# Half of the sequence delivered in reverse order by the attention itself, instead of by a trip through DRAM

## The diff under test

- The queries of chunks 3, 4 and 5 are laid out backward on the way in: chunk 3 gets the queries 512 down to 385, chunk 4 640 down to 513, chunk 5 a zero query (there is no token 768) and then 767 down to 641. Their outputs go to tiles 5, 4 and 3 of `x_sb` (`tile_of`). The mask for their keys is `j < C - i`, so `gram_mask` becomes two masks (256 KB in place of 128).
- Token 384 would be row 0 of tile 3, and its query belongs to chunk 3. Its product with the state is computed apart (`middle`): in steps 6 and 7, for each of two `g`, four matmuls of one weight column (`q_row`) with 96 columns of the state, into row 0 of bank `pb[g]`; ACT copies one row of 384 into `x_sb`. Tile 3 is set to zero by POOL at the start, and in steps 10 and 11 the output of chunk 5 is added to it by DVE at the place where `new_state` stood.
- In steps 10 and 11 nothing updates the state any more: the eight products of `update` and the two adds of `new_state` are left out, and so are the gated keys of POOL (steps 8 and 9). ACT's output copy is replaced there by DVE's add. In step 11 `old_values` waits for that add.
- `mirror_x`, `x_rows`, `x_mem`, `load_x`, `next_x` and POOL's copies back to `x_sb` are gone; `g`, `h` and the turning read and write `x_sb` itself.

```diff
+def tile_of(c):
+    return c if c < NC // 2 else NC + NC // 2 - 1 - c
+def query_order():
+    forward = np.arange(HALF).reshape(-1, C)
+    backward = C * np.arange(NC // 2 + 1, NC + 1)[:, None] - np.arange(C)[None, :]
+    return np.concatenate([forward, backward]).reshape(-1)
...
 SP, attention
-            sp.dma_start(gram_mask[:], cst["c_gram"]).then_inc(s_const, 16)
+            sp.dma_start(gram_mask[:].rearrange("p a n -> p (a n)"), cst["c_gram"]).then_inc(s_const, 16)
...
+            sp.dma_start(q_row[:].rearrange("p b a -> p (b a)"), q_mid).then_inc(s_q_row, 16)
             mirror_u(sp, mem)
...
-            for n in range(NC - 1):
-                for g in range(2):
-                    sp.wait_ge(s_y[g], NC + n + 1)
-                mirror_x(sp, mem, x_sb, n)
 POOL
+            nc.gpsimd.memset(x_sb[:, last_tile:last_tile + B * DM], 0.0).then_inc(s_blank, 1)
...
                 def gated_keys():
-                    if not prep:
+                    if not prep or pp // 2 == NC - 1:
 DVE
+                def output(g):
+                    if not chain or it < NC - 1:
+                        return
+                    if s == NPAIR - 2:
+                        dve.wait_ge(s_mid_out[g], 2)
+                    x = x_part_of(x_sb, it, 2 * par + g)
+                    nc.vector.tensor_tensor(x, product(5, g), x, ALU.add).then_inc(s_y[g], 1)
                 def new_state(g):
...
+                    if it == NC - 1:
+                        output(g)
+                        return
 ACT
                 def output(g):
...
+                    if it == NC - 1:
+                        return
+                def middle(g):
+                    if it != NC // 2:
+                        return
+                    act.wait_ge(s_blank, 1)
+                    act.wait_ge(s_mid[g], par + 1)
+                    nc.scalar.copy(x_part_of(x_sb, NC - 1, 2 * par + g)[0:1],
+                                   pb[g][0:1].rearrange("p (h d) -> p h d", h=H)[:, :, 0:D]).then_inc(s_mid_out[g], 1)
...
                 high(0, 0)
+                middle(0)
+                middle(1)
                 x_part(2, 0, 0)
 PE
                 def old_values(g):
-                    if s > 0:
+                    if s == NPAIR - 1:
+                        pe.wait_ge(s_y[g], s)
+                    elif s > 0:
                         pe.wait_ge(s_state[g], s)
+                def middle(g):
+                    if it != NC // 2:
+                        return
+                    pe.wait_ge(s_q_row, 16)
+                    pe.wait_ge(s_state[g], s - 1)
+                    pe.wait_ge(s_first_t[g], pp)
+                    pe.wait_ge(s_ntc[g], pp)
+                    for p in range(HP):
+                        last = nc.tensor.matmul(
+                            pb[g][0:1, C * p:C * p + C].rearrange("p (o d) -> p o d", d=DP)[:, :, 0:D],
+                            q_row[:, 2 * par + g, p:p + 1], state[:, 2 * par + g, p], start=True, stop=True)
+                    last.then_inc(s_mid[g], 1)
                 def update(g):
-                    if not chain:
+                    if not chain or it == NC - 1:
                 def keys(g):
...
+                    if it == NC // 2:
+                        pe.wait_ge(s_mid_out[g], par + 1)
...
                 x_part(1, 0, 1)
+                middle(0)
+                middle(1)
                 solve(1, 0)
 layers
-            sp.wait_ge(s_spill, 16 * (U_MOVES + sum(X_MOVES[:-1])))
-            load_x(0)
+            sp.wait_ge(s_spill, 32)
...
-            mirror_x(sp, side, x_sb, len(X_MOVES) - 1)
...
-            for n in range(B):
-                pool.wait_ge(s_sfree, USE["h", n, ST - 1] + 1)
-                nc.gpsimd.tensor_copy(x_tiles(n), x_now[:]).then_inc(s_keep, 1)
...
-                    nc.vector.tensor_tensor(x_now[:, item[2]], bank_of(item)[:, 0:DM], x_now[:, item[2]],
-                                            ALU.add).then_inc(s_sfree, 1)
+                    xt = x_at(n, item[2])
+                    nc.vector.tensor_tensor(xt, bank_of(item)[:, 0:DM], xt, ALU.add).then_inc(s_sfree, 1)
```

More of the change, by code:

```diff
@@ L44, in attn_constants @@
     strict = (j < i).astype(np.float32)
-    gram_mask = np.concatenate([-strict, strict], 1)
+    backward = (j < C - i).astype(np.float32)
+    gram_mask = np.stack([np.concatenate([-strict, m], 1) for m in (strict, backward)], 1)
     merge = np.zeros((C, LEVELS, H, C // 2), np.uint8)
@@ L88, in mirror_u, with attention @@
     sp.dma_start(by_columns(u_mem[1:half], 2), by_columns(u[S - 1:half:-1], 2)).then_inc(mem["s_spill"], 16)
[L91 to L109, removed]
+def attention(nc, ctx, x_sb, q_t, q_mid, k, v, beta, cst, mem):
     def sb(name, shape, dt):
@@ L123, in attention @@
     ident_h = sb("ident_h", [C, C], F16)
-    gram_mask = sb("gram_mask", [C, 2 * C], F32)
+    gram_mask = sb("gram_mask", [C, 2, 2 * C], F32)
+    q_row = sb("q_row", [C, B, HP], F32)
     merge_mask = sb("merge_mask", [C, LEVELS, H * C // 2], U8)
@@ L165, in attention @@
     s_q = [sem(f"s_q{n}") for n in range(NQ)]
+    s_q_row = sem("s_q_row")
     s_v = two("s_v")
@@ L198, in attention @@
     s_y = two("s_y")
+    s_mid = two("s_mid")
+    s_mid_out = two("s_mid_out")
+    s_blank = sem("s_blank")
     s_state = two("s_state")
@@ L211, in gram_bank, with x_part_of @@
         return (pb, zb, xb, cb)[2 * g + j if pp == 0 else 0][n]
+    def x_part_of(x, c, b):
+        at = (tile_of(c) * B + b) * DM
+        return x[:, at:at + DM].rearrange("p (h d) -> p h d", h=H)
     X_ORDER = (
@@ L576, in output @@
                         return
-                    at = (it * B + 2 * par + g) * DM
-                    nc.scalar.copy(x_sb[:, at:at + DM].rearrange("p (h d) -> p h d", h=H), product(5, g)).then_inc(s_y[g], 1)
+                    if it == NC - 1:
+                        return
+                    nc.scalar.copy(x_part_of(x_sb, it, 2 * par + g), product(5, g)).then_inc(s_y[g], 1)
+                def middle(g):
[5 more added lines that the diff above has]
+                                   pb[g][0:1].rearrange("p (h d) -> p h d", h=H)[:, :, 0:D]).then_inc(s_mid_out[g], 1)
                 def keys(g):
@@ L992, in mlps @@
     work = sb("work", [C, ST, DM], F32)
-    x_now, rows_n = work, work
+    rows_n = work
     fold = work[:].rearrange("p (a t) d -> p a t d", a=2)
@@ L1376, in end @@
                 dve.wait_ge(s_dn, FT * (2 * n + half + 1))
-                if n < B and half == 0:
-                    dve.wait_ge(s_keep, n + 1)
                 for t in range(HT):
@@ L1433, in side_work @@
                 if kind == "g":
-                    pe.wait_ge(s_x, 16 * XD * (n + 1))
                     for t in range(ST):
-                        last = nc.tensor.matmul(bank[:, 0:DM], u4[:, t].rearrange("p a r -> p (a r)"), x_now[:, t],
+                        last = nc.tensor.matmul(bank[:, 0:DM], u4[:, t].rearrange("p a r -> p (a r)"), x_at(n, t),
                                                 start=(t == 0), stop=(t == ST - 1))
@@ L1447, in side_work @@
                         pe.wait_ge(s_sfree, USE["h", n, ST - 1] + 1)
+                    cols = slice(C * item[3], C * item[3] + C)
                     for t in range(HT):
-                        last = nc.tensor.transpose(bank[:, C * t:C * t + C],
-                                                   work[:, tile(n, item[2], t), C * item[3]:C * item[3] + C], ident[:])
+                        at = tile(n, item[2], t)
+                        rows = rows_n[:, at, cols] if n >= B else x_at(n, at)[:, cols]
+                        last = nc.tensor.transpose(bank[:, C * t:C * t + C], rows, ident[:])
                 elif kind == "A":
@@ L1486, in build @@
         x_sb = ctx.enter_context(nc.sbuf_tensor("x_sb", [C, NC * B * DM], F32))
-        x_rows, x_mem, u_mem, y_mem = [
+        u_mem, y_mem = [
             nc.dram_tensor(name, shape, F32, kind="Internal").ap()
-            for name, shape in (("x_rows", (HALF, B * DM)), ("x_mem", (HALF, B * DM)),
-                                ("u_mem", (HALF, RANK)), ("y_mem", (B, HALF, DM)))]
-        mem = {"U": moe_U, "x_rows": x_rows, "x_mem": x_mem, "u_mem": u_mem,
+            for name, shape in (("u_mem", (HALF, RANK)), ("y_mem", (B, HALF, DM)))]
+        mem = {"U": moe_U, "u_mem": u_mem,
                "s_spill": ctx.enter_context(nc.semaphore("s_spill"))}
         with ExitStack() as own:
-            attention(nc, own, x_sb, q_t, k, v, beta,
+            attention(nc, own, x_sb, q_t, q_mid, k, v, beta,
                       {"c_gram": c_gram, "c_merge": c_merge, "c_first": c_first, "c_ident": c_ident}, mem)
```

42 lines of the change are left out of this document (13 added, 29 removed).

## The program it belongs to

```python
# 1. attention: a recurrence with the delta rule over 768 tokens
k_n = k / (norm(k) + 1e-6)
for t in range(S):
    y[t] = q[t] @ state
    v_old = k_n[t] @ state
    state = state + beta[t] * outer(k_n[t], v[t] - v_old)
# 2. first layer, on x = y as (B, S, DM)
u = x + (x.T @ U @ V).T
x = u + relu(u @ w_ch1) @ w_ch2
# 3. second layer
u = x + real(fft(fft(x, axis=1), axis=2))
un = (u - mean) / sqrt(var + 1e-6)
out = u + relu(un @ w_ch1) @ w_ch2
```

## Baseline

| | |
|---|---|
| median of 3 runs | 1131.04 us (1130.59 to 1131.32) |
| the profiled execution's own time | 1130.91 us |
| its span, first to last instruction | 1129.1 us |
| mean granted TensorE clock | 0.974 |
| PE busy | 1077.2 us, 95% |
| DVE / ACT / POOL busy | 546.2 / 398.6 / 178.9 us |

### Profiler output for the unedited kernel

How to read it: one execution, slowest core, us unless ns; L and a number is a source line. 1 busy time by engine, 2 the same in 40 slices (tenths; PEclk the granted TensorE clock), 3 DMA queues, 4 the chain that set the end, 5 groups by cost and what they waited for, 6 DMA issues and landing times.

```text
span 1129.1 us, 23952 instructions
## 1 busy us (share of the span) xinstructions
PE 1077.2 (95%) x10258; PEld 1026.1 (91%) x10258; DVE 546.2 (48%) x1082; ACT 398.6 (35%) x758; POOL 178.9 (16%) x225
## 2 busy tenths in 40 slices
PE   4899999999999849999999999999999999999998
PEld 3698888889889839999999999999999999999998
DVE  6777777777776235242222234265333435424221
ACT  2667666666676214231111112133212212211211
POOL 6343344444443100000000000000000000000000
PEclk9899999999999768999999999999999999999999
DMA  5122122222211143311002000021010010000001
GB/s 120 35 49 45 35 48 49 49 50 49 49 45 65 66 125 109 98 43 43 1 1 70 2 1 1 1 84 57 8 36 21 1 39 25 2 22 22 21 22 42
DMA packets 86544, 46.50 MB, mean 41 GB/s; under 512 B 53492, under 2 KB 84776, under 8 KB 86440
## 3 DMA queue, kind: packets, MB, share of 16 engines
q1 hardware_dynamic: 86440, 44.98, 14.3%
HBM read 35.53 MB, written 11.85 MB: 42 GB/s over the span
## 4 chain that ended last, share of the span: by engine, by line
PE 62%; DVE 1%; DMA 1%; SPq 0%; ACT 0%; issue 0%; DVEq 0%
PE dn L1392 9%; PE up L1394 9%; PE dn L1394 9%; PE up L1392 9%; PE dn L1393 9%; PE up L1393 9%; PE sd L1392 2%; PE sd L1393 2%; PE sd L1394 2%; PE sd L1449 1%; PE sd L1436 1%; DMA stage<-moe_V 0%; DMA stage<-moe_w_ch 0%; PE sd L1442 0%; DVE work L1308 0%; PE sd L1461 0%
## 5 line engine op out<-in xcount | busy, mean ns | idle before, releaser
L1296 DVE SCALAR_TENSOR_TENSOR hid_l<-up,hid_h 128x384 fp32r<-128x384 f32 x192 | 107.1, 558 | 377.2 <-ACT hid_h L1243 377.1
L1243 ACT ACTIVATE hid_h<-up 128x384 fp32r<-128x384 f32 x192 | 94.3, 491 | 504.1 <-PE up L1394 504.1
L1392 PE MATMUL dn<-w2h,hid_h 128*128 128x384 f32 x576 | 198.7, 345 | 0.4
L1392 PE MATMUL up<-act_h,w1h 128*128 128x384 f32 x576 | 194.2, 337 | 1.2 <-DVE act_l L1312 1.2
L1394 PE MATMUL up<-act_h,w1l 128*128 128x384 f32 x576 | 194.9, 338 | 0.0
L1393 PE MATMUL up<-act_l,w1h 128*128 128x384 f32 x576 | 194.1, 337 | 0.0
L1393 PE MATMUL dn<-w2l,hid_h 128*128 128x384 f32 x576 | 193.8, 337 | 0.0
L1394 PE MATMUL dn<-w2h,hid_l 128*128 128x384 f32 x576 | 193.7, 336 | 0.0
L401 DVE CAST_PREDICATED zi<-merge_mask,zb 128x512 f16<-128x512 uint8 x144 | 99.1, 696 | 25.7 <-PE zb L678 24.5
L1392 PEld LDWEIGHTS up<-act_h,w1h 128*128 128x128 f32 x576 | 108.8, 189 | 2.0 <-DVE act_l L1312 1.6
L1392 PEld LDWEIGHTS dn<-w2h,hid_h 128*128 128x128 f32 x576 | 108.1, 188 | 2.2 <-issue 1.6
(11 more groups left out here) (150 smaller groups left out, 1658.6 us busy)
## 6 DMA issues: line engine op xcount, KB each, us to landing
stage<-moe_w_ch SPq DMA_DIRECT2D x24, 384.0 KB, 3.8
kq_t<-q_t SPq DMA_DIRECT2D x24, 256.0 KB, 3.5
k_raw<-k SPq DMA_DIRECT2D x24, 192.0 KB, 3.4
v_in<-v SPq DMA_DIRECT2D x24, 192.0 KB, 3.2
x_rows<-x_sb SPq DMA_DIRECT2D x6, 384.0 KB
work<-x_sb SPq DMA_DIRECT2D x4, 576.0 KB, 3.9
work<-x_mem SPq DMA_DIRECT2D x4, 576.0 KB, 5.2
y_mem<-x_sb SPq DMA_DIRECT2D x12, 192.0 KB, 6.9
```

Of the source, the lines that this page charges most:

```text
L1243: nc.scalar.activation(hid_h[:, f % 2], up_b[f % 2][:, 0:HALF], ACT.Relu).then_inc(s_hh, 1)
L1296: nc.vector.scalar_tensor_tensor(hid_l[:, f % 2], up_b[f % 2][:, 0:HALF], 0.0, hid_h[:, f % 2], ALU.max, ALU.subtract).then_inc(s_hl, 1)
L1392: nc.tensor.matmul(bank, ah, bh, start=start, stop=False)
```

## Forecast, written ahead of the run

PE was taken to bound full attention steps and layers, latency only the seams; passage -4.66, step 10 -0.65, `middle` +1.94 and start +0.10 summed to -3.27 us, giving 1127.8 us, range 1124.5 to 1132.0.

## Measured

The edit hardly moved the run time (-0.44%).

The changed kernel takes 1125.8 us (median of 6 runs, 1124.87 to 1127.25) against 1131.07 us of the kernel before (6 runs, 1130.59 to 1131.32). The ratio is 0.9956, with a 95% interval of 0.9944 to 0.9969: 5.3 us less, where the forecast was 3.3 less, 1127.8. The profiled execution took 1127.25 us with a span of 1125.4; against the profiled execution of before (1130.91) it is 3.7 us shorter. It is the slowest of its six, and the runs of this kernel lie 2.4 us apart where the six of before lie 0.7 apart (17 later ones of before 2.1).

A forecast was written before the change was run, and what follows sets the result against it.

The forecast's parts named there:

- What bounds: Whole kernel: PE bounds the attention's full steps and the layers; latency sets the time only at the seams between.
- The block opens earlier: End of step 11: DVE adds the output itself, with no last state update, so the block opens 1.73 us earlier.
- Issues: Passage before the first `up`: the two issues of x go, gaining 1.39 us.
- V's landing: Passage before the first `up`: V lands 2.7 us after its last issue instead of 4.24, gaining 1.54 us.
- From V to the first `up`: Passage: 16.0 us of dependent work stays unchanged, and the missing store of x_rows counts 0.
- Step 10: End of step 10: without the output copy ACT is up to date and `old_values` starts earlier, gaining 0.65 us.
- `middle`: Steps 6 and 7: 16 instructions a step at 0.081 us, less PE's idle time, lose 0.97 us each, 1.94 in all.
- The start: Start of the kernel: masks grown by 128 KB land later, losing 0.1 us (0 to 0.5).
- Rival (a): Steps 6, 7 and passage: `middle` priced by weight loads, V landing as late as before; +0.1 us, 1131.2; chance 0.27.
- Rival (b): Steps 6 and 7: PE's clock falls during `middle`, net +2.7 us, 1133.8; chance 0.07.
- Rival (c): Step 11: the clock stays at full, saving 9.3 us, 1118.5; chance 0.03.
- The clock: Behind step 7: moments of the clock's switches may shift, 2 us either way, given no sign.

The follow-up runs named there:

- tiny ones: Changed kernel with two loads of x put back ahead of U's, each moving only one partition's 3 x 16 numbers: 1127.0 us.
- early loads: Changed kernel with U, identity, V and the first two pieces of the weights loaded during step 10 into a dead third of `nr`: 1119.36 us.
- the first two fillings: Changed kernel with 6 and 2 unused 512-column products ahead of the first two of five waits in step 11: 1122.64 us.
- the waits filled: Changed kernel with 17 unused 512-column products ahead of five waits of step 11: 1118.63 us.
- the bridge: Changed kernel with early loads, unused products ahead of step 11's five waits, and 10 more through the passage to the first `up`: 1108.23 us.

## Looking back

### Why the prediction was right, point by point

- *What bounds.* PE bounds the attention's full steps and the layers; only the seams are latency. Shown: steps 8 and 9 and the layers kept their lengths, with loads and POOL's work gone from them.
- *The block opens earlier.* Right to 0.01 us, and undone by keeping the update.
- *Issues.* Mis-sized: 1.39 forecast, 2.18 measured. I kept U's own issue at 1.03 us, as if it were its price; it was lengthened by the traffic queued in front. The two x loads put back brought it back (1.04), tiny ones did not (0.41).
- *V's landing.* Mis-sized: I took 2.7 us between 2.2 and 4.24; it is 2.19, the lower bound, that of a load with little in its way. The old 4.24 was queueing: 4.04 with the whole loads put back, 2.21 with tiny ones. The rule of the Trainium skill's page "DMA: Bandwidth & Descriptors" (Anatomy of one DMA, written for GpSimd's queue) put it at 2.2, an estimate that agrees with the 2.19 of this trace.
- *From V to the first `up`.* I took no change, and it is 0.47 shorter, 0.40 of it the second load of weights (3.50 to 3.10 us), beside which the store of `x_rows` no longer runs. In the eight traces without the store that have this load in the passage it takes 2.85 to 3.10 us; no run puts the store back alone. I had taken 0 for the store.
- *Step 10.* Right to 0.01 us, and by the reason that the timeline shows, ACT's lateness.
- *`middle`.* 1.94 forecast, 2.20 measured; the stream's price was right (0.081 a product against 0.0825), the idle time that it would use up too. Of the remaining 0.26, 0.16 is entering and leaving the group, taken at 0.15 a step: from the end of the product in front to `solve` it is 1.54 us in step 6 and 1.50 in step 7 where 1.44 was reckoned, with the hand-over of 0.13 ahead of it in step 6. The last 0.1 is not explained.
- *The start.* Nothing is lost there against the trace of before (-0.05). But see the clock, below: against other kernels with the same instructions the changed kernel's two traces are late by then.
- *Rival (a)*, weight loads as price: wrong, 0.0825 against 0.139. (0.139 was a group's length by its count; with 128 weight columns 8 instructions take 1.11 us and 16 take 2.00, so each further one costs 0.11.) *Rival (b)*, a fall of the clock in steps 6 and 7: didn't come, 1.00 in both. *Rival (c)*, the clock up in step 11: didn't come by itself, but its reckoning was worth more than the chance I gave it: when it was brought about, step 11 lost 8.0 us of the 9.3 reckoned, or 6.5 to 6.7 against the short kind of step 11 (under *The clock*). Step 11 of the kernel before stayed at 0.50 through 18.53 busy us. The Trainium skill's page "TensorE: Matmul & The Clock Gate" (Part 1) says that sustained activity releases the full clock; that row doesn't bear it out.
- *The clock.* I gave it up to 2 us and no sign. Against the trace of before it costs, in the two traces of the changed kernel, 0.74 in step 11 (it falls 4.0 us after the first `old_values`, before it was 5.4) and 0.46 around the first `up`. In five of the kernels above whose step 11 has the same instructions up to its last output product (without `middle`, update kept, loads put back whole and tiny, early loads) the step took 23.55 to 23.77 us; in the three looked at in windows of 0.5 us it fell 6.1 to 6.3 us after the first `old_values`. So lengths up to 1.5 us apart occur, and both traces of the changed kernel have the long one, beside the longest times of their sets.

The start differs too. Step 0 of the changed kernel, and of the kernel with the first two fillings, whose instructions are the same up to there:

```profile
50.92:82.06 31.14, 30.61 (x526) 28.10 (x523) 22.05 (x44) 20.37 (x38) 12.92 (x16) 0.95 0.15 30
...
51.30:80.89 29.59, 29.03 (x526) 26.53 (x523) 22.06 (x44) 20.45 (x38) 12.89 (x16) 1.00 0.16 32
```

Both traces of the changed kernel have such a stretch at half clock in step 0 and begin step 6 at 230.06; nine traces of other kernels with the same instructions up to there begin it at 228.88 to 230.07, on average 0.65 us earlier. So two places make the two traces long, by some 1.4 and 0.65 us, and together they are more than enough for the 1.6 us between 3.7 (traces) and 5.3 (medians). That the runs near the median are short in these places is an inference, since no trace of them exists, and their mean clock, which less time at half clock would raise, doesn't support it: in the first set the two slow runs have 0.977, three of the quicker ones 0.976 and one 0.979. Where the 1.6 us come from stays open.

The forecast came out too small by 2.0 us. Between the traces it was too small by 0.45 us, which is the balance of a passage taken too cautiously (1.8 us) against the clock (1.2) and `middle` (0.3): that it is so small is in part luck. The other 1.6 us is the open distance between traces and medians. The signs and causes of the large terms were right; the sizes of the issues and of V's landing were not.

### What to carry to other kernels

Look at the granted clock of the last, thin steps of a pipeline before counting their instructions: there 21 of 25 us ran at half clock with PE busy nearly throughout, and unused products of 512 columns put ahead of the waits bought this kernel 6.8 us, more than the whole change. An issue's duration in a trace is not its price when large transfers are queued in front of it; take both it and the landing from a like load with nothing large in front. When a trace stands at the edge of its kernel's times, compare its stages with traces of sister kernels before its terms are added up. Loads that open a stage can go into memory that the stage before has finished with.

### What the runs showed of the hardware that I had not expected

- The issue of the first load of U on SP's queue takes 0.37 us with nothing large in front and 1.04 us behind 1152 KB; the landing of V's last 96 KB goes from 2.2 to 4.0 us. A load of one partition's 48 numbers is not cheap to issue: 0.81 and 0.71 us, against 0.65 and 0.61 for the whole 576 KB from the same places.
- The clock, once at half in step 11, did not return while PE was busy 4.00 of 4.00 us with fp32 products of 48 and 96 columns in two successive windows; it did return 2.9 to 6.2 us after the first `up` (384 columns) in the eleven traces without the bridge.
- The moment of the fall shifts step 11 between 23.6 and 25.1 us for the same instructions, and a second stretch at half clock in step 0 makes that step 31.14 us long instead of 29.59. That this makes the spread between executions is not shown: with the waits filled the runs lie 1.4 us apart, with the early loads alone, whose waits are not filled, 1.0, and 0.6 with the bridge (4 runs each).
